# First block of the first feed-forward group in plain float32, and a reordered start, in a fused linear-attention and two-layer feed-forward kernel

### What does this kernel compute?

```python
# attention with a decaying state: r, k, v of shape (4, 8, 768, 48), w and u of shape (8, 48)
for t in range(S):
    cur = einsum('bhd,bhe->bhde', u * k[t], v[t])
    y[t] = einsum('bhd,bhde->bhe', r[t], state + cur)
    state = w * state + einsum('bhd,bhe->bhde', k[t], v[t])
x = y reshaped to (3072, 384)
h = maximum(maximum(x @ w1, x @ w2), x @ w3)          # each 384 x 768
x2 = h @ w_out                                        # 768 x 384
xn = x2 / sqrt(mean(x2 * x2) + 1e-6) * rms_g
out = (silu(xn @ w_gate) * (xn @ w_val)) @ w_out2     # 384 x 1536 twice, 1536 x 384
```

### What does the change do?

- Block 0 of group 0 is computed by `plain_hidden` and `plain_project`: one float32 product each from the unsplit weights `wraw` and the unsplit `xraw` and `hB`, instead of three float32r ones. They wait for the moved pieces of x and for y, not for the splits. `hidden_hi` and `hidden_lo` of that block go. Weight block 0 is still split, for the later groups, but last: the order is now 1, 2, 3, 4, 5, 0, and ACT does a split ahead of the place of attention in its block.
- `A` has three buffers; `diagonal(q)` waits for `attend(q - 2)` in place of `attend(q - 1)`. In a place, ACT runs `take_y` before `diagonal`, DVE runs `prep` before `sum_current`.
- The tables are made in one loop: each step grows the w side, takes its own reciprocal and, two steps late, makes the 1/w side. w is loaded straight into pw.
- rd of q = 0 is made on DVE. POOL's second and third rd stand around `scale_k(0)`, and `current(2)` no longer waits for y.
- PE: 16 dummy products first and 2 after the first sums, in place of 10 and 12; none between the first attends and 6 in place of 10 at their end; `sum_first(1)` stands ahead of the transposes. ACT: one small copy at the start, `take_current(1)` ahead of PKn's copy, diagonals 2 and 3 right behind it.

```diff
-        A = sb(att, "A", [P, 2, 2, DUO, C])
+        A = sb(att, "A", [P, 3, 2, DUO, C])
...
-            sp.dma_start(wcol[:], w).then_inc(cols_loaded, 16)
+            sp.dma_start(pw[:, 0, :], w).then_inc(cols_loaded, 16)
...
-            prep_r(0)
+            pool.wait_ge(r_prepped, 1)
             prep_r(1)
+            scale_k(0)
             prep_r(2)
-            scale_k(0)
             prep_r(3)
             scale_k(1)
             pool.wait_ge(u_loaded, 16)
-            pool.wait_ge(y_ready, Q0)
             current(SIZES[0])
...
+            def plain_hidden(which, t):
+
+                if which == 0:
+                    pe.wait_ge(wA_loaded[0], 16)
+                for c in (1, 2, 0):
+                    if which == 0:
+                        pe.wait_ge(y_evac, Q0)
+                        pe.wait_ge(p3_moved[c], 32)
+                    last = nc.tensor.matmul(h_b[which][:, 0:t], wA_at(wraw, 0, which, c), xraw[:, c, 0:t],
+                                            start=(c == 1), stop=(c == 0))
+                last.then_inc(h_ready, 1)
+
+            def plain_project(t):
+
+                pe.wait_ge(max2, 1)
+                for d in range(KC):
+                    last = nc.tensor.matmul(y_b[d][:, 0:t], wA_at(wraw, 0, 3, d), hB[:, 0, 0:t], start=True, stop=False)
+                last.then_inc(acc_done, 1)
+
             def hidden(g, f, which):
                 n, t = F1 * g + f, SIZES[g] * C
+                if n == 0:
+                    plain_hidden(which, t)
+                    return
                 if which == 0:
                     wait(pe, h_copied, n)
-                    if g == 0:
-                        pe.wait_ge(wA_lo, f + 1)
+                    if n <= F1:
+                        pe.wait_ge(wA_lo, n)
...
             pe.wait_ge(onesr_ready, 1)
-            keep_warm(h2y_b[:, 0], 10)
+            keep_warm(h2y_b[:, 0], 16)
             pe.wait_ge(ublock_loaded, 16)
             sum_first(0)
-            keep_warm(h2y_b[:, 0], 12)
+            keep_warm(h2y_b[:, 0], 2)
             scores(0, FIRST[0], 3)
+            sum_first(1)
             pe.wait_ge(consts_ready, 2)
...
             scores(1, FIRST[1], 3)
-            sum_first(1)
-            pe.wait_ge(pkn_ready, 1)
             for q in range(Q0):
                 if 2 <= q + 1 < Q0:
                     scores(q + 1, FIRST[(q + 1) % 3], 3)
                 attend(q, FIRST[q % 3], 3)
-                keep_warm(y12_b[:, 1], 2 if q < Q0 - 1 else 10)
+            pe.wait_ge(pkn_ready, 1)
+            keep_warm(y12_b[:, 1], 6)
...
-                wait(act, y_ready, q - 1)
+                wait(act, y_ready, q - 2)
...
                         q = work[f, part]
+                        take_y(q, at_b)
                         if q + 2 < NQ:
                             diagonal(q + 2)
-                        take_y(q, at_b)
...
+                    if g == 0 and f + 1 < F1:
+                        wA_high((f + 2) % F1)
                     slot_work(f, "w1")
                     slot_work(f, "w2")
-                    hidden_hi(g, f)
+                    if F1 * g + f > 0:
+                        hidden_hi(g, f)
                     slot_work(f, "w3")
                     slot_work(f, "out")
-                    if g == 0 and f + 2 < F1:
-                        wA_high(f + 2)
...
+            act.wait_ge(filled, 1)
+            nc.scalar.copy(p3[:, 0, 0:1], eps[:])
             act.wait_ge(consts_ready, 1)
             take_current(0)
             diagonal(0)
             diagonal(1)
+            take_current(1)
             act.wait_ge(transposed, 1)
...
-            take_current(1)
+            diagonal(2)
+            diagonal(3)
             for q in range(Q0):
-                if q + 2 < Q0:
-                    diagonal(q + 2)
                 take_y(q, FIRST[q % 3])
-                if q == 1:
-                    wA_high(0)
...
+                if q + 2 < NQ:
+                    prep(q + 2)
                 if q % 2 == 0 and q // 2 + 1 < NCH:
                     sum_current(q // 2 + 1)
-                if q + 2 < NQ:
-                    prep(q + 2)
...
-                            if g == 0 and f + 1 < F1:
-                                wA_low(f + 1)
+                            if g == 0:
+                                wA_low((f + 1) % F1)
...
-            for n in range(6):
+            def grow(n):
                 m = 1 << n
                 by = pw[:, n, :, None].broadcast_to([P, NPAIR, m])
                 nc.vector.tensor_tensor(PK[:, :, HB - 2 * m:HB - m], PK[:, :, HB - m:HB], by, ALU.mult)
                 nc.vector.tensor_tensor(PR[:, :, HB + m:HB + 2 * m], PR[:, :, HB:HB + m], by, ALU.mult)
+                nc.vector.reciprocal(ipw[:, n, :], pw[:, n, :])
...
+            for n in range(6):
+                grow(n)
...
+                if n > 1:
+                    shrink(n - 2)
                 then(nc.vector.tensor_tensor(pw[:, n + 1, :], pw[:, n, :], pw[:, n, :], ALU.mult))
             nc.vector.tensor_tensor(pw[:, 7, :], pw[:, 6, :], pw[:, 6, :], ALU.mult)
             first_current(0)
...
+            then(shrink(4))
+            shrink(5).then_inc(tables, 1)
             dve.wait_ge(tables, 1)

             prep(0)
+            nc.vector.tensor_tensor(rd[0:R, 0], rbuf[0:R, 0, own(0), :], PR[0:R, own(0), :], ALU.mult).then_inc(r_prepped, 1)
+            dve.wait_ge(onesr_ready, 1)
+            first_current(1)
             nc.vector.tensor_tensor(PKw, PK[:, :, :].rearrange("p (h m) c -> p h m c", h=2),
...
             prep(1)
-            dve.wait_ge(onesr_ready, 1)
-            first_current(1)
...
-                if q == 2:
-                    wA_low(0, (0, 2))
-            wA_low(0, (2, 3))
+            prep(Q0)
             x_low(0)
-            prep(Q0)
             sum_current(SIZES[0])
             prep(Q0 + 1)
```

More of the change, by code:

```diff
@@ L424, in attend @@
                         last = nc.tensor.matmul(bank[out, half, y], vbuf[:, c % RING, col:col + out.stop - out.start],
-                                                A[:, q % 2, half, e, :], start=(n == 0), stop=True)
+                                                A[:, q % 3, half, e, :], start=(n == 0), stop=True)
                 if n < UPD:
@@ L450, in hidden @@
                 for c in range(KC):
-                    if f == 0 and which == 0:
+                    if which == 0 and (f == 0 or n == 1):
                         pe.wait_ge(x_ready, KC * g + c + 1)
@@ L458, in project @@
                 t = SIZES[g] * C
-                pe.wait_ge(h_lo, F1 * g + f + 1)
+                if F1 * g + f == 0:
+                    plain_project(t)
+                    return
+                pe.wait_ge(h_lo, F1 * g + f)
                 if f == 0:
@@ L616, in diagonal @@
                         h = 2 * (DUO * (q % 2) + e) + half
-                        last = nc.scalar.mul(A[:, q % 2, half, e, :], ident[:], cur[:, c % 2, h:h + 1])
+                        last = nc.scalar.mul(A[:, q % 3, half, e, :], ident[:], cur[:, c % 2, h:h + 1])
                 last.then_inc(diag_ready, 1)
@@ L626, in take_y @@
                     wait(act, x_ready, KC * g)
+                    if g == 1:
+                        act.wait_ge(h_ready, 3)
                     for chunk in range(KC):
@@ L843, in place_scores @@
                 nc.vector.memset(carrier[:, q % 4:q % 4 + 1], 0.0)
-                nc.vector.copy_predicated(A[:, q % 2],
+                nc.vector.copy_predicated(A[:, q % 3],
                                           mask[:, None, None].bitcast(U32).broadcast_to([P, 2, DUO, C]),
@@ L880, in hidden_lo @@
                 t = SIZES[g] * C
-                dve.wait_ge(h_hi, F1 * g + f + 1)
+                dve.wait_ge(h_hi, F1 * g + f)
                 nc.vector.tensor_tensor(hl[:, f % 2, 0:t], hB[:, f % 2, 0:t], hh[:, f % 2, 0:t].bitcast(F32),
@@ L889, in slot_work, with wA_low @@
                 sum_state(q, at_b)
+                if q + 2 < NQ:
+                    prep(q + 2)
                 if q % 2 == 0 and q // 2 + 1 < NCH:
                     sum_current(q // 2 + 1)
-                if q + 2 < NQ:
-                    prep(q + 2)
[L895 to L902, removed]
+            def wA_low(f):
+                dve.wait_ge(wA_hi, 3 * (f if f > 0 else F1))
+                cut = slice(f * W1F, (f + 1) * W1F)
+                nc.vector.tensor_tensor(Wl[:, cut], wraw[:, cut], Wh[:, cut].bitcast(F32), ALU.subtract).then_inc(wA_lo, 1)
             def group(g, tail=None):
@@ L915, in group @@
                             maximum(g, f, 2)
-                            if (f, "out") not in work:
+                            if (f, "out") not in work and F1 * g + f > 0:
                                 hidden_lo(g, f)
@@ L939, in _ @@
             nc.vector.memset(PK[:, :, HB - 1:HB], 1.0)
-            nc.vector.memset(PR[:, :, HB:HB + 1], 1.0)
+            then(nc.vector.memset(PR[:, :, HB:HB + 1], 1.0))
             dve.wait_ge(cols_loaded, 16)
```

(19 more changed lines are left out.)

9 lines of the change are left out of this document (8 added, 1 removed).

### Where does the old version spend its time?

One profiled execution on the slowest core, in us unless ns is written; L12 is line 12 of the kernel. 1 busy time (PEld: TensorE's weight loads), 2 busy tenths in 40 slices (PEclk: granted clock), 3 DMA queues, 4 the chain that ended last, 5 costly groups with the idle time before them and its releaser, 6 DMA issues.

```text
span 860.4 us, 13472 instructions
## 1 busy us (share of the span) xinstructions
PE 845.8 (98%) x5318; PEld 696.0 (81%) x5318; DVE 355.9 (41%) x645; ACT 307.0 (36%) x659; POOL 145.9 (17%) x142
## 2 busy tenths in 40 slices
PE   8889899999999999999999999999999999999998
PEld 6689887777877877788888888888888888888886
DVE  6775644544444444344324322522432252343221
ACT  3554433433334333244444323232332323233212
POOL 4633423323233230012334000000000000000000
PEclk9999999999999999999999999999999999999999
DMA  7622331311312310211211000000000000000000
GB/s 257 220 78 86 118 101 53 114 53 53 114 53 69 99 53 1 83 38 56 73 56 37 1 37 1 1 37 1 0 37 0 0 0 37 0 0 37 1 1 37
DMA packets 43286, 45.00 MB, mean 52 GB/s; under 512 B 3520, under 2 KB 37376, under 8 KB 43232
## 3 DMA queue, kind: packets, MB, share of 16 engines
q1 hardware_dynamic: 43136, 44.21, 16.4%
q10 hardware_dynamic: 96, 0.05, 0.0%
HBM read 38.35 MB, written 4.72 MB: 50 GB/s over the span
## 4 chain that ended last, share of the span: by engine, by line
PE 93%; DVE 2%; ACT 2%; issue 2%; DMA 1%; SPq 0%; DVEq 0%; ACTq 0%
PE h_b L438 12%; PE h_b L439 11%; PE h_b L440 11%; PE h2y_b L438 9%; PE h2y_b L439 8%; PE h2y_b L440 8%; PE y_b L439 6%; PE y_b L438 6%; PE y_b L440 6%; PE at_b L439 3%; PE at_b L438 3%; PE at_b L440 3%; PE at_b L401 3%; PE at_b L424 3%; ACT A L617 1%
## 5 line engine op out<-in xcount | busy, mean ns | idle before, releaser
L438 PE MATMUL h_b<-xh,Wh 128*128 128x512 f32 (+1 forms) x360 | 136.8, 380 | 5.0 <-DVE Wl L900 2.6
L439 PE MATMUL h_b<-xl,Wh 128*128 128x512 f32 (+1 forms) x360 | 133.6, 371 | 0.0
L440 PE MATMUL h_b<-xh,Wl 128*128 128x512 f32 (+1 forms) x360 | 133.1, 370 | 0.0
L769 ACT CAST hh<-hB 128x512 fp32r<-128x512 f32 x72 | 44.7, 621 | 163.4 <-DVE hB L1040 161.0
L764 ACT ACTIVATE hA<-h_b 128x512 f32<-128x512 f32 x72 | 43.1, 598 | 125.3 <-PE h_b L440 125.2
L617 ACT ACTIVATE A<-ident,cur 128x128 f32<-128x128 f32 x192 | 61.3, 391 | 72.3 <-DVE cur L828 51.9
L439 PE MATMUL y_b<-hl,Wh 128*128 128x512 f32 (+1 forms) x228 | 86.3, 379 | 0.0
L438 PE MATMUL y_b<-hh,Wh 128*128 128x512 f32 (+1 forms) x228 | 86.3, 378 | 0.0
L440 PE MATMUL y_b<-hh,Wl 128*128 128x512 f32 (+1 forms) x228 | 86.1, 378 | 0.0
L438 PEld LDWEIGHTS h_b<-xh,Wh 128*128 128x128 f32 x360 | 68.4, 190 | 19.1 <-issue 6.7
L1040 DVE TENSOR_TENSOR hB<-h2y_b,hA 128x512 f32<-128x512 f32 x36 | 24.9, 692 | 137.3 <-PE h2y_b L440 137.3
(11 more groups left out here) (152 smaller groups left out, 1547.1 us busy)
## 6 DMA issues: line engine op xcount, KB each, us to landing
kbuf<-in_kT SPq DMA_DIRECT2D x24, 256.0 KB, 3.3
rbuf<-in_rT SPq DMA_DIRECT2D x24, 256.0 KB, 4.1
knbuf<-in_k SPq DMA_DIRECT2D x24, 192.0 KB, 2.6
vbuf<-in_v SPq DMA_DIRECT2D x24, 192.0 KB, 3.9
x<-in_wA SPq DMA_DIRECT2D x6, 768.0 KB, 7.8
rnbuf<-in_r SPq DMA_DIRECT2D x22, 192.0 KB, 2.4
out_t<-xraw SPq DMA_DIRECT2D x5, 768.0 KB, 3.6
wst<-in_gv SPq DMA_DIRECT2D x6, 384.0 KB, 3.1
```

What stands on the lines that cost most here:

```text
L438: nc.tensor.matmul(bank[:, 0:n], hi, xhi, start=first, stop=False)
L439: nc.tensor.matmul(bank[:, 0:n], hi, xlo, start=False, stop=False)
L440: return nc.tensor.matmul(bank[:, 0:n], lo, xhi, start=False, stop=last)
L769: nc.scalar.copy(hh[:, f % 2, :], hB[:, f % 2, :]).then_inc(g_hi, 1)
```

### What were the times without the change?

| | |
|---|---|
| median of 3 runs | 858.25 us (857.54 to 859.04) |
| the profiled execution's own time | 862.17 us |
| its span, first to last instruction | 860.4 us |
| mean granted TensorE clock | 0.998 |
| PE busy | 845.8 us, 98% of the span |
| DVE, ACT, POOL busy | 355.9, 307.0, 145.9 us |

### What happened to the run time?

Change in run time: -0.82%.

The changed kernel takes 851.78 us, median of four runs (851.06 to 852.24), against 858.43 of the kernel before (857.54 to 859.04): 6.65 us less, a ratio of 0.9918 with a 95% interval of 0.9900 to 0.9936. It is faster; the forecast of 848.7 was 3.1 us too low, inside its range.

What follows compares the result with a forecast made beforehand. PE's waits in the first 113 us were taken as the bound, PE being saturated behind. Front -6.6, group 0 -5.1, group 1 -2.3 make -14.0; clock +4.5 leaves -9.5, so 848.7 us, range 842.5 to 853.5.

Steps and rivals of the forecast that it cites:

- the saving is the same for both: Step taking the 9.5 us saving off both the profiled execution (862.17) and the median of the runs (858.25).
- The front: Stretch before group 0's first product: shorter chain starts that product at 22.3 instead of 28.87 us, -6.6 us.
- the fall of the clock: Clock falls between 13 and 16 us: 2.2 us in attention, 2.3 on the first plain products, +4.5 together.
- the arrival of the pieces: End of the front: moved pieces of x land 3.45 us after ACT's first issue at 18.8, so at 22.3.
- (a): The forecast: clock falls in attention, -14.0 + 4.5 = -9.5, 848.75 us, or 852.7 if profiled; chance 0.55.
- (b): Rival: the clock holds through the new front, -14.0, 844.3 us; chance 0.24.
- The row: Profile row of old group 0's sparse stretch from 39.9 us: PE works 1.83 of 4.9 us, then 3.7 at half clock.
- Group 0: Waits, their drains and the slow stretch go, less the plain products' price and remaining waits: -5.1 us.
- The plain block: Block 0 of group 0: twelve plain products at 0.43 us against 0.36 for three reduced ones, +0.8 us.
- Group 1: Two waits of scores for ACT's copy of y, 2.1 us, go with their drains: -2.3 us.
- (c): Rival: loads pace group 0, chunk 3's late vbuf makes PE stand 3 us in block 2: -4.8, 853.4; chance 0.13.
- (d): Rival: slower, the clock does not come back in group 0, costing 25 us more: 874 us; chance 0.05.

Runs made afterwards that it cites:

- e6: Changed kernel with the weight split put back behind the place of attention: 860.51 us.
- e10: Kernel before with only the third buffer of A and the new front: 857.17 us.
- e9: Changed kernel with the old front of the kernel before (tables, rd, dummies, start order); plain block, three buffers, new order and split ahead stay: 851.72 us.
- e2: Changed kernel with the dummies of e1 and two more each behind the first scores and inside the first attend: 851.43 us.
- e1: Changed kernel with two dummy products put back behind each of the first three attends: 852.91 us.
- e4: Kernel before with only the third buffer of A, take_y ahead of diagonal and prep ahead of sum_current: 859.53 us.
- e5: e4 with the split of weight block f + 2 moved ahead of the place of attention; block 0 still split products: 854.73 us.
- e3: Kernel before with the whole change except the plain block 0, weight split behind the place: 857.24 us.
- e12: e2 with 12 dummies in place of 6 behind the last attend, and 4 and 3 around the first scores in place of 2 and 2: 850.75 us.

### Why was the prediction right in sign and too large?

- **The sum against the profiled execution was right; carrying it over to the medians was the error.** Forecast -9.5, measured between the two traces -9.9. The step that failed is "the saving is the same for both". The first trace was taken in an execution whose clock came up at 14.3 us, so 22 dummies ran at half clock and the front was 28.9 us. The second trace of before has 25.4. Against it the changed kernel's stages read -0.8, -3.7 and -1.8, in all -6.2 of span, close to the 6.65 between the medians. The excess of 3.9 us of the profiled execution over the median stood in the text and was not asked about: it was a part of the very term that the change was to save.
- **The front** was sized -6.6 at full clock, of which the fall of the clock was to take 2.2: -4.4, measured -4.2 in that pair of traces. Scores at 9.44 (9.8 said), first product at 24.64 (22 to 25), clock down from 14.0 (13 to 16). That the two terms add up so well is partly luck, since both were too large. With the clock up the same front ends at 23.67 (e6), which is 5.2 ahead of 28.87, so the fall cost 1.0 and not 2.2. What was mis-sized is the arrival of the pieces: the 3.45 us from the first issue were read where the issue was at 23.6, and with the issue at 18.6 they became 4.9. The text named late pieces in its bounds, not in the sum.
- **What the front is worth over all runs** is 0.8 us by the second trace of before, 1.1 by e10 and not told from nothing by e9. Two things eat what the shorter chain saves. Where the clock falls, attention takes longer; where it holds, the first product waits for the pieces and starts at 23.30 (e2), 23.67 (e6) or 24.30 (e1), while the old front has it at 23.79 (e9).
- **The clock.** Forecast (a) against (b), beside which stood the table "Why this matters for your kernels" of the page "TensorE: Matmul & The Clock Gate" of the Trainium skill, came out as (a) in the profiled execution: no hole on PE between 9.4 and 14.0 us was above 0.6 us, and the clock fell. The row served better than the rule there, but it is no rule either: in the trace of e6 the same front, with the same holes, kept the clock up. The low stretch also ended at 24.3, ahead of block 0, not in it, so the 2.3 us charged to the plain products were not paid.
- **Group 0**: -5.1 was sized at full clock, and full clock it had; measured -3.7, so 1.4 too large. Less those 2.3 us the forecast was -2.8, and the two errors cancel in part. So over the whole sum: -6.6, -5.1, -2.3 and +4.5 were forecast, and -5.2, -3.7, -2.1 and +1.0 are what the traces show. The waits named in group 0 did go, though the cause was mixed up. The order `take_y`, `diagonal` alone gives nothing (e4); the split ahead of the place gives 5.2 (e5), and without it the changed kernel is no faster than before (e6). The text named all three in one breath and would not have told them apart.
- **The plain block** was priced +0.8 on PE with the early start as its gain. Its record of 256 columns lasts 379 ns, and six of them end 1.46 us after the first start, 0.216 us apart as priced. Its worth, with the new order of the splits that goes with it, is the step from e5 to e9, 2.4 us by the differences to before, of two sets whose intervals just overlap.
- **Group 1** -2.3: measured -2.1 between the first traces, -1.8 against the second. Right.
- **Rivals.** (c), loads: POOL waited for chunk 3's vbuf until 30.1 us, 2.6 earlier than before, and ACT waited 0.4 us for the `cur` of that chunk and 1.1 for that of chunk 4; PE did not wait. (d): the clock was back before the first product.
- **The range.** Its low end of 842.5 does not follow from its text: (b) less the 0.9 us between group 0's term and its bound is 843.4. It changes nothing here.

The plain record, from the view of line 448 (duration ns min/median/max), and six of them in the timeline:

```profile
L448 PE MATMUL h2y_b<-xraw,x x6: 379/379/379, 28.1 to 29.2; 128*128 128x256 f32 x6
...
28.10 1.46 PE L448 MATMUL h2y_b<-xraw,x 128*128 128x256 f32 x6
```

### What carries over to other kernels?

A profile is one execution. Where it lies above the median of the runs, find the stage that holds the excess before pricing a saving in it; here two traces of one kernel differ by 3.4 us in the one stage that the largest term was read from. In a queue that serves two chains, put the work that waits for nobody (the weight split) ahead of the work that waits for another engine: that one move was worth more than the rewritten start. When a chain on TensorE is shortened by taking dummies out, check the clock behind it: here the same small products then ran at half speed in most traces. And ask what the shorter chain will meet: small moves that are issued earlier can land while larger loads are still on their way, and then take longer.

### What did the runs show of the hardware?

In the five traces with ten first dummies, of the same start, the clock came up at 14.3, 5.6, 7.0, 4.5 and 6.1 us, so when it rises is not set by the kernel alone (14.3 and 5.6 are the same kernel); in the nine with sixteen it was up between 5.1 and 7.7. The profile's granted clock prints 1.00 for the time before the first rise, which hides it: the duration of a dummy (628 or 389 ns) tells it. In e5 the clock rose at 4.5 and was down again from 7.9 to 11.3, in the middle of the twelve dummies, after PE had stood idle for 1.1 us until 6.6. The clock also fell with PE nominally busy 4.2 of 5.2 us, when that work was small tiles (the window 8.8 to 14.0 of the changed kernel). It does not always: in e6 the same front was busy 4.3 of the same 5.2 us, and the clock held.

```profile
8.80:14.00 5.20, 4.33 (x64) 3.14 (x63) 3.91 (x9) 4.37 (x15) 2.11 (x3) 1.00 1.01 351
14.00:18.80 4.80, 4.37 (x101) 3.57 (x97) 2.57 (x10) 2.40 (x9) 2.44 (x4) 1.00 0.99 366
```

In e3 and e10, again with this front, it fell at 12.6 and 13.0 us. In e12 the same attention with 4, 3 and pairs of dense products between left PE no idle time from 8.4 to 14.0 us, and the mean clock of all four runs was 0.999 or 1.000.
